# Smaller tiles in the first strided attention units, and a prologue whose loads wait for each other

## The edit

A tile of units 2 and 3 covers two residues in place of four: 24 queries by 24 keys, four tiles on the 128 partitions in groups of 32, where it was 48 by 48, two tiles in groups of 64. A unit still has four stacks. GpSimd now shifts the scores of both units (D2 as well as D3), so that the exponentials of unit 2 are also taken in one call for each of the two halves. The values of these units take twice the columns and are loaded on 88 of 128 partitions. ScalarE splits weight slice 2 ahead of the last x of the prologue (W2 before H3); one dummy matmul ahead of S1 is gone. In SyncE's sequence each of the later loads waits until a certain earlier one has landed.

```diff
-EARLY_RES, EARLY_NJ = 4, CHUNK // STRIDE
+EARLY_RES, EARLY_NJ = 2, CHUNK // STRIDE
-LOCAL, FULL, FIRST, LATER = Kind(TL, KL, TL), Kind(TS, TS, HALF), Kind(TE, KE, HALF), Kind(TR, KR, TL)
-FIRST_K = ER_TILES * TE + HALF - TE
+LOCAL, FULL, FIRST, LATER = Kind(TL, KL, TL), Kind(TS, TS, HALF), Kind(TE, KE, TL), Kind(TR, KR, TL)
+FIRST_K = ER_TILES * TE + TL - TE
-SHIFTED = 3
+SHIFTED = 2
-ACT_BEFORE = "X0 X1 X2 C0 X3 W0 H0 C1 C2 W1 H1 C3 H2 H3 W2"
-POOL_BEFORE = "G0 D3 G1 G2 G3 R1 R2"
+ACT_BEFORE = "X0 X1 X2 C0 X3 W0 H0 C1 C2 W1 H1 C3 H2 W2 H3"
+POOL_BEFORE = "G0 D2 D3 G1 G2 G3 R1 R2"
-FILLERS = {("S", 1): 2, ("S", 2): 1, ...}
+FILLERS = {("S", 1): 1, ("S", 2): 1, ...}
-        "mask_first": fill(strided_mask(HALF, EARLY_NJ, 0, EARLY_NJ, EARLY_RES)),
+        "mask_first": fill(strided_mask(TL, EARLY_NJ, 0, EARLY_NJ, EARLY_RES)),
...
             def load_first_values(i):
-                sp.dma_start(v_first[i][:, :], v[0, 2 + i, :, 0:FIRST_VC]).then_inc(v_loaded[2 + i], 16)
+                sp.dma_start(v_first[i][0:HALF + KE, :], v[0, 2 + i, 0:HALF + KE, 0:FIRST_VC]).then_inc(v_loaded[2 + i], 16)
...
             load_w_in(1)
+            sp.wait_ge(v_loaded[0], 16)
             load_w_in(2)
+            sp.wait_ge(v_loaded[1], 16)
             load_w_out(0)
+            sp.wait_ge(win_loaded[0], 16)
             rest_tiles(0)
+            sp.wait_ge(v_loaded[2], 16)
             rest_tiles(1)
+            sp.wait_ge(win_loaded[1], 16)
             load_w_in(3)
+            sp.wait_ge(win_loaded[2], 16)
             load_w_out(1)
             constant(mask_r, "mask_later", mask_r_loaded)
+            sp.wait_ge(wout_loaded[0], 16)
             load_later(0)
+            sp.wait_ge(v_rest_loaded[1], 16)
             load_later(1)
...
             for f in range(4, FT):
+                sp.wait_ge(win_loaded[f - 2], 16)
                 load_w_in(f)
+                sp.wait_ge(wout_loaded[f - 4], 16)
                 load_w_out(f - 2)
```

More of the change, by code:

```diff
@@ L233 @@
 DVE_BEFORE = "M0 M1 E0 M2 M3 E1 E2 E3 R0 L0 L1 L2 L3"
-ACT_BEFORE = "X0 X1 X2 C0 X3 W0 H0 C1 C2 W1 H1 C3 H2 H3 W2"
-POOL_BEFORE = "G0 D3 G1 G2 G3 R1 R2"
-FILLERS = {("S", 1): 2, ("S", 2): 1, ("S", 3): 1, ("P", 0): 3, ("V", 0): 6, ("P", 1): 1, ("V", 1): 1, ("V", 2): 1}
+ACT_BEFORE = "X0 X1 X2 C0 X3 W0 H0 C1 C2 W1 H1 C3 H2 W2 H3"
+POOL_BEFORE = "G0 D2 D3 G1 G2 G3 R1 R2"
+FILLERS = {("S", 1): 1, ("S", 2): 1, ("S", 3): 1, ("P", 0): 3, ("V", 0): 6, ("P", 1): 1, ("V", 1): 1, ("V", 2): 1}
 def jobs_of(names):
@@ L443, in build @@
                 got.append(sb(f"{name}{i}", [P, cols], F32, offset=at))
-        assert at >= wout_hi_at + 4 * 4 * C
+        assert at >= wout_hi_at + 3 * 4 * C
         prob_first, at = [], steps_at
```

## What the kernel has to compute

```python
B, H, S, D = 4, 8, 576, 64
scores = (q @ k.T) / 8
rel = pos[:, None] - pos[None, :]
mask_local = (rel >= 0) & (rel < 32)                              # heads 0 to 3
mask_strided = (rel >= 0) & (pos[None, :] % 32 == pos[:, None] % 32)   # heads 4 to 7
attn = softmax(where(mask, scores, -1e9)) @ v        # -> x: 2304 tokens x 512

h = x @ w_in                                          # 512 x 2048
g = where(h >= 1, h, where(h <= -1, 0, (h + 1) ** 2 / 4))
x2 = g @ w_out                                        # 2048 x 512

do_compute = x2 @ w_skip > 0                          # rows with a positive skip score
e_idx = argmax(x2[do_compute] @ w_gate)               # one of 8 experts a row
out = x2;  out[do_compute] += gate * (relu(x2 @ w1[e]) @ w2[e])
```

## The kernel as it stood

| | |
|---|---|
| time, median of 3 runs | 480.88 us (479.59 to 482.54) |
| profiled execution, own time | 480.97 us |
| its span | 479.0 us |
| TensorE busy | 470.4 us, 98% of the span |
| VectorE / ScalarE / GpSimd busy | 42% / 38% / 37% |
| granted TensorE clock | full in all 40 slices |
| DMA, mean over the span | 95 GB/s; 274 to 385 in the first four slices (48 us) |

### Profiler output for the unedited kernel

The page is one execution under the profiler, slowest core; times in us unless marked ns, Lnnn a source line. Parts: engine busy times, 40 slices in busy tenths (PEclk is TensorE's granted clock), DMA queues, the critical chain, the costliest instruction groups (busy, mean ns, idle before and its releaser), DMA issues.

```text
span 479.0 us, 10661 instructions
## 1 busy us (share of the span) xinstructions
PE 470.4 (98%) x4457; PEld 411.1 (86%) x4457; DVE 201.0 (42%) x492; ACT 182.7 (38%) x413; POOL 176.5 (37%) x196
## 2 busy tenths in 40 slices
PE   8899999999999999999999999999999999999996
PEld 4688888899999988888988889899999898888895
DVE  5564656334332244553335545433552432322322
ACT  5586687533222233333323433333222322222222
POOL 1499675842222233532414234232223222131321
PEclk9999999999999999999999999999999999999999
DMA  8997224113000015131115310000300046650001
GB/s 307 385 385 274 77 101 136 32 53 133 0 0 1 0 53 182 53 103 34 51 31 185 103 49 4 3 1 18 133 0 2 0 178 240 241 177 1 1 1 68
DMA packets 20130, 45.49 MB, mean 95 GB/s; under 512 B 2538, under 2 KB 4204, under 8 KB 20080
## 3 DMA queue, kind: packets, MB, share of 16 engines
q1 hardware_dynamic: 19696, 44.40, 26.4%
q10 hardware_dynamic: 288, 0.38, 0.3%
q0 software_dynamic: 96, 0.02, 0.0%
HBM read 36.19 MB, written 8.78 MB: 94 GB/s over the span
## 4 chain that ended last, share of the span: by engine, by line
PE 96%; DVE 1%; DMA 1%; issue 1%; POOL 0%
PE bank L1208 42%; PE bank L1234 42%; PE bank L1039 4%; PE bank L987 3%; PE bank L1007 2%; PE bank L1145 1%; PE bank L1126 1%; DMA qk<-in_qk_dram 1%; PE bank L1219 1%; POOL prob_first L1922 0%; DVE prob_first L1359 0%; DVE row_max L1363 0%; PE bank L968 0%; DVE skip_terms L1535 0%; DVE sum_terms L1370 0%
## 5 line engine op out<-in xcount | busy, mean ns | idle before, releaser
L1991 POOL TENSOR_TENSOR g_lo<-act_f,g_hi 128x384 fp32r<-128x384 f32 x96 | 97.4, 1014 | 220.9 <-ACT g_hi L1884 220.8
L1875 ACT ACTIVATE act_f<-act_f,half_col 128x384 f32<-128x384 f32 x96 | 59.2, 616 | 207.1 <-DVE act_f L1604 207.0
L1604 DVE TENSOR_SCALAR act_f<-bank 128x384 f32<-128x384 f32 x96 | 53.4, 556 | 176.7 <-PE bank L1208 168.2
L1208 PE MATMUL bank<-x_hi,win_hi 128*128 128x384 f32 x380 | 86.7, 346 | 0.1
L1234 PE MATMUL bank<-wout_hi,g_hi 128*128 128x512 f32 x285 | 84.2, 403 | 0.0
L1208 PE MATMUL bank<-x_hi,win_lo 128*128 128x384 f32 x380 | 83.4, 337 | 0.0
L1208 PE MATMUL bank<-x_lo,win_hi 128*128 128x384 f32 x380 | 82.5, 334 | 0.0
L1234 PE MATMUL bank<-wout_hi,g_lo 128*128 128x512 f32 x285 | 81.1, 392 | 0.0
L1234 PE MATMUL bank<-wout_lo,g_hi 128*128 128x512 f32 x285 | 81.0, 392 | 0.0
L1884 ACT CAST g_hi<-act_f 128x384 fp32r<-128x384 f32 x96 | 49.2, 512 | 64.6 <-DVE act_f L1607 60.3
L1208 PEld LDWEIGHTS bank<-x_hi,win_hi 128*128 128x128 f32 x380 | 66.5, 188 | 7.3 <-issue 0.8
(11 more groups left out here) (143 smaller groups left out, 307.2 us busy)
## 6 DMA issues: line engine op xcount, KB each, us to landing
w_early<-in_w_dram SPq DMA_DIRECT2D x4, 2048.0 KB, 9.1
out_dram<-y_rows SPq DMA_DIRECT2D x18, 256.0 KB, 2.6
win_raw<-in_w_in_dram SPq DMA_DIRECT2D x16, 256.0 KB, 8.9
wout_raw<-in_w_out_dram SPq DMA_DIRECT2D x16, 256.0 KB, 9.5
y_dram<-y_rows SPq DMA_DIRECT2D x15, 256.0 KB, 2.8
qk<-in_qk_dram SPq DMA_DIRECT2D x6, 608.0 KB, 3.8
qk<-in_qk_dram SPq DMA_DIRECT2D x6, 599.0 KB, 4.7
v<-in_v_dram SPq DMA_DIRECT2D x6, 576.0 KB, 3.7
```

What stands on the lines that cost most here:

```text
L1208: mm = pe.matmul(h_ps[s % 2][:, 0:CH], w[:, f, P * k:P * (k + 1)], x[:, k, cols], start=(at == 0 and s >= AHEAD), stop=(at == len(order) - 1))
L1604: dve.tensor_scalar(tile, h_ps[s % 2][:, 0:CH], -1.0, 1.0, ALU.max, ALU.min).then_inc(clip_ready, 1)
L1875: act.activation(tile, tile, ACT.Square, bias=half_col[:, 0:1], scale=0.5).then_inc(square_ready, 1)
L1991: pool.tensor_tensor(g_lo[:, s % RING, :], act_f[:, s % 2, :], g_hi[:, s % RING, :].bitcast(F32), ALU.subtract).then_inc(g_lo_ready, 1)
```

## Timing with the edit

New time over old: 1.0163, so slower.

| | before | after |
|---|---|---|
| time, median | 481.01 us (479.59 to 482.54) | 487.69 us (486.23 to 491.49) |
| ratio to before | | 1.0163, 95% interval 1.0135 to 1.0191 |
| profiled execution, own time / span | 480.97 / 479.0 us | 491.49 / 489.6 us |
| TensorE busy | 470.4 us | 475.0 us |
| TensorE's first five slices of 12 us, busy tenths | 8 8 9 9 9 | 5 9 9 9 6 |

The kernel is 1.6% slower, 6.7 us in the median. The profiled execution of after is its slowest one, so a second profile of the same kernel is shown with the experiments.

A forecast was written before the change was run, and what follows sets the result against it. TensorE was taken to bound the kernel. Earlier probabilities (-1.0), longer value products (+1.0) and a pause perhaps vanishing (-0.6) summed to about -0.6 us, giving 480.3 us, range 478.3 to 482.2 us.

The forecast's parts named there:

- probabilities are ready about 1 us sooner: Prologue, units 2 and 3: smaller strided units shorten VectorE, ScalarE and GpSimd work, giving probabilities about 1 us sooner.
- The value products grow by 0.5 us each: Prologue, units 2 and 3: 64 small matmuls take 1.2 us, adding 0.5 us to each of two value products.
- may eat part of the early gain: Prologue, units 2 and 3: the two score products grow like the value products, possibly offsetting some gain; no separate size.
- The pause of 1.28 us in the value product: Middle of unit 3's value product, labelled "issue": later loads may let it vanish; given half, 0.6 us.
- The change acts only in the prologue: Before the main loop: the change only shifts when that loop's matmuls start, at 22.16 us; TensorE's later work is unchanged.
- later weights have tens of microseconds of slack: Weight loads after the early ones: they were said to have tens of microseconds of slack.
- The way to the other side: Prologue: the pause stays, score products delay the chain too, the main loop starts 1.3 us later, 482.2 us.

## Afterwards

### Why the prediction was wrong

The forecast was 480.3 us, a small gain, within 478.3 to 482.2 us; the kernel took 487.69.

**Main cause.** The smaller tiles double the matmuls of two attention units in the prologue, and TensorE then runs out of instructions. It stops in the scores of the second of these units for 2.6 to 3.3 us in the profiles of the changed kernel, and the trace names nothing that it waits for ("issue"). Behind the pause it runs at about half speed there: six dummy matmuls take 2.68 and 2.35 us instead of 1.46. The first whole step of the main loop begins 4.0 to 4.8 us later. That the number of matmuls makes the pause is shown by the run that kept the old tiles, orders and loads and issued the matmuls of these units twice: a pause of 2.46 us after the same 223 matmul records of TensorE, and 487.28 us against 479.58 before. The smaller tiles without the waits that pace SyncE's loads took 488.76 us. That it is the supply of instructions which runs out is read from the trace, as told below.

**Second cause, mostly hidden behind the first.** Since SyncE works through its sequence in order, pacing its loads also holds back what stands behind them: the score loads of the next batch went out at 48.7 to 49.8 us instead of 31.7, and TensorE waited 0.9 us for them in one profile and 4.5 in the other, which is that of the slowest execution (491.49 us). The paced loads alone, with the old tiles, took 487.40 us; with the same pacing and these two loads moved forward in the sequence, 479.78 against 479.58 before. Moving them ahead in the whole change still left 486.60 us, as the pause stayed.

Point by point:

- *The work of the other engines shrinks, and probabilities are ready about 1 us sooner.* Right for the first strided unit: its exponentials took 0.59 us, forecast about 0.5, before 1.91, and ended at 10.97 us instead of 11.94. The gain went unused, since TensorE stood still from before that moment until 12.07 us.
- *The value products grow by 0.5 us each, 64 small matmuls taking 1.2 us.* Right in size: 1.13 us.
- *The score products "may eat part of the early gain".* This is the step that failed first. They were priced by the time of a matmul alone, and the supply of instructions behind it was left out. By their time the scores of that unit grew from 0.68 to about 1.1 us (0.80 and 0.32); the pause that their number brought was 2.6 to 3.3 us.
- *The pause of 1.28 us in the value product may vanish with paced loads, at even odds.* The direction was right, with one profile of each kernel: the smaller tiles without pacing had 2.02 us there, with it 0.57 to 1.19, and the old tiles with pacing 0.98 or none. But that pause was taken as a matter of DMA load alone, and not as a sign that TensorE was near the end of its instructions in this stretch. The same sign stood in the trace of before.
- *The change acts only in the prologue, and "later weights have tens of microseconds of slack".* This step failed too. No wait of TensorE on the weights is seen, but the loads of the next batch stand behind them in SyncE's sequence. Before, they were needed at 48 us, 16 us after they had been issued; issued 17 to 18 us later, they came late, in the main loop.
- *The way to the other side*: 482.2 us, with the pause staying and the scores delaying the chain. The mechanism is near, the size far off, since no new pause and no stretch at half clock were in it.

The instruction supply can be followed in the traces. In all five profiles with the doubled matmuls TensorE stops after 223 matmul records and again after 475, in the last value product; in the kernel before, and with the paced loads alone, it stops once, after 347, at the same place of that product, 13 records before its end (12 with the smaller tiles). From 347 to 475 are 128 matmul records, as many as the doubling adds up to there, and with the weight load that the trace lists beside each they are 256 instructions.

A queue that the trace calls "instruction" (q8) moves single packets of 16,384 bytes, and each of these twelve pauses ends 1.3 to 1.7 us after such a packet has ended: the one after 223 records behind the first packet, the one after 347 behind the second, the one after 475 behind the third. In the first profile of the changed kernel the first packet ran from 9.57 to 10.55 us, the next began at 16.44 us, and TensorE went on at 12.07 us. The kernel before reaches its 223rd record only near the end of the first value product (12.36 to 13.26 us), when the first packet, ended at 10.68 us, has long come. With the paced loads and the two loads moved ahead, on the old tiles, the second packet ended at 17.90 us and no pause is seen; in the kernel before it ended at 19.07 us, and TensorE stood until 20.48 us.

The trace does not say whose instructions a packet holds, so that link is read from places and times; no run acted on the packets themselves. The Trainium skill (Runtime: NRT & Kernel Launch, Instruction fetch mechanics) says that an engine refills its instructions in blocks of 16 KiB, that is 256 instructions, with a DMA queue of its own, and that this is hidden by the pace of issue. The packets agree in size, and so do the 256 instructions by which the stop moved. Hidden it is not here: the first pause takes 2.46 to 3.35 us of TensorE's time in every run with the doubled matmuls.

Left open: what would bring the first packet sooner. It began at 9.57 to 10.64 us in all eight profiles, with paced loads and without; no run thinned the loads in flight near 9 us.

### What to carry over

Where a stage is made of very small matmuls, count instructions and not only their time; a pause "issue" of the engine that no data explain is a warning that more of them will cost more than their duration. Before making a queue wait for anything, list all that stands behind it in the same sequence, and when each is needed. And price each part of a combined change alone: here two parts that cost about 8 and 9 us alone gave about 7 together, and undoing only one of them left the kernel as slow as it was.

### What the hardware showed unexpectedly

TensorE stood still after the same 223 matmul records in all four kernels with the doubled matmuls: for 2.58 and 3.31 us in the changed kernel, 3.35 us without the paced loads, 3.04 us with two loads moved ahead, 2.46 us with the old tiles and each matmul issued twice. With the smaller tiles alone the granted clock was 0.50 (1.2 GHz) from 12 to 16 us, TensorE having been idle from 10 to 12. In the first profile of the whole change the dummy matmuls took just as long there (2.68 us for six), while the clock's row showed 1.00: the matmuls' own times told more than that row. Not every such pause has this price: behind the one of 2.46 us with the old tiles the six took 1.46 us, and in that run the granted clock was 0.50 only behind the second pause of 2.31 us, from 26 to 32 us. A wait of 4.5 us early in the main loop likewise cost a further stretch at 0.50, from 56.5 to 61 us.
